# One causal convolution and two gated MLPs on one core: the first block's weight pieces, the convolution's end in halves, the last store in two

## The chip, the cores and the metric

One core of one Trainium2 chip runs the whole program. The time is that of the device for one execution, in microseconds; lower is better. The engines are TensorE (PE), VectorE (DVE), ScalarE (ACT), GpSimd (POOL) and SyncE (SP); each takes its own instructions in order and waits for the others by semaphores.

## The reference, cut to what matters

```python
B, S, D = 4, 4096, 192            # x; weight is [8 heads, 7 taps]
w = softmax(weight, axis=-1)      # per head; a head covers 24 channels
x_pad = zeros(6 tokens) ++ x      # causal
y0[b, s, c] = sum_k w[head(c), k] * x_pad[b, s + k, c]
# tokens = 16384, all float32
y1 = (sigmoid(y0 @ w_gate) * (y0 @ w_val)) @ w_out      # 192 -> 1536 -> 192
out = (relu(y1 @ w_in2) ** 2) @ w_out2                  # 192 -> 2048 -> 192
```

## The kernel before, in words

The tokens are cut into 32 blocks of 128 positions, each with the four batches: 512 columns. Channels lie on partitions: 128 "main" channels, and 64 "rest" channels of which two batches share a column group. Every float32 operand is split into a high part (rounded to the matrix format `fp32r`) and the low part left over, and a product is made of high x high, low x high and high x low. ScalarE makes the high parts, VectorE the low parts (GpSimd those of the second MLP's weights).

A block of the first MLP (`gated`) is 12 tiles of 128 hidden channels. On TensorE, per tile: `in1`, nine pairs of products (gate on the lower 64 rows, value on the upper) into `hp`, then `out1` of the tile three steps back, five pairs into `acc`. ScalarE takes the sigmoid (`activate`), VectorE the product with the value (`hidden`, `prod_done`), ScalarE its high part (`round_hi`), VectorE its low part (`rest_lo`, `lo1_done`), which `out1` waits for. In block 0 VectorE also runs the convolution of block 1, one tap a tile on both channel groups (`conv_tap`).

The weights come in pieces through four staging slots: SyncE loads piece n when the low part of piece n - 4 is done. Pieces 0 to 2 are the first halves of gate and value (the first three tiles of them split out), 3 the first third of `w_out`, 4 to 6 the second halves (first used at tile 6, `SECOND_HALF`), 7 and 8 the rest of `w_out`, 9 and on the second MLP's. `FIRST_AT` is the table, tile: pieces, by which ScalarE (`piece_hi`) and VectorE (`piece_lo`) take pieces 4 to 8 in block 0, in the tile ahead of that tile's sigmoid and product.

Block 0 has a head of its own. TensorE turns x by transposes (`turn_rest`, `turn_main`), with some products on zeros between (`idle`), and does five of the seven taps on the main channels as products with diagonals (`first_taps`); VectorE does the rest channels and two taps (`first_conv`), then adds the two. The result is split (`x0_high`, `x0_low`), and SyncE exchanges its halves between the lower and the upper partitions (`swap_first`) and spreads the rest (`spread_x0`). `first_tiles` does tiles 0 to 2 in three parts, by slices of the channels: own, spread, swapped.

The last block ends with transposes of the result back to token rows and a store in three DMAs (`store_last`).

Of the kernel before, what the change touches and what calls it, by code (L numbers as in the profile page):

```python
# [20 lines left out]
def conv_gated_squared_mlp(nc, x, weight, w_gate, w_val, w_out1, w_in2, w_out2, out):  # L21
# [16 lines left out]
    IDLE = (5, 1)  # L38
# [7 lines left out]
    with ExitStack() as ctx:  # L46
# [125 lines left out]
        hi2_done = sem("hi2_done")  # L172
        x0_hi = sem("x0_hi")
# [3 lines left out]
        turn_copied = sem("turn_copied")  # L177
        xT_copied = sem("xT_copied")
# [6 lines left out]
        w1_lo = sem("w1_lo")  # L185
        conv_step = sem("conv_step")
# [3 lines left out]
        lo2_done = sem("lo2_done")  # L190
        x0_lo = sem("x0_lo")
# [73 lines left out]

        def gate_of(j, t):
# [7 lines left out]
        HALVES = (slice(0, N // 2), slice(N // 2, N))  # L274

# [18 lines left out]
        FIRST_AT = {1: [4], 2: [5], 3: [6], 4: [7], 6: [8]}  # L294
# [6 lines left out]
        def _(sp):  # L301
# [24 lines left out]
            def swap_first():  # L326

                xs = x0_home(0).bitcast(F32)
                sp.wait_ge(x0_hi, 2)
                sp.dma_start(xs[lower, 2, :], xs[upper, 0, :]).then_inc(high_swapped, 16)  # L330
                sp.dma_start(xs[upper, 2, :], xs[lower, 0, :]).then_inc(high_swapped, 16)
                sp.wait_ge(x0_lo, 2)
# [48 lines left out]
            swap_first()  # L381
            load_x(2)
            for n in range(FIRST, PIECES1 + 6):
# [33 lines left out]
            sp.wait_ge(o_room, 16 * (NB + 3))  # L417
# [62 lines left out]
        def _(pe):  # L480
# [13 lines left out]
            def first_tiles():  # L494

                pe.wait_ge(x0_lo, 2)
# [701 lines left out]
```

## Time and profile before

| | us |
|---|---|
| median of 3 runs | 2347.14 |
| lowest, highest run | 2346.88, 2349.18 |
| profiled execution, its own time | 2347.37 |
| its span, first to last instruction | 2345.6 |
| TensorE busy in it | 2335.0 |
| VectorE busy | 1883.7 |
| ScalarE busy | 1277.0 |
| GpSimd busy | 149.6 |

The chain of work that ended last is TensorE's for 99% of the span, so the table is read from its side: what counts is where TensorE waits or runs below its full clock. In rows of a timeline a start is exact; busy times of neighbours on one engine overlap by some hundredths to a tenth, so the cost of an instruction in a row of them is the distance to the next start.

### The profile page before, as it was taken

What the parts mean: (1) busy time and instruction counts of PE and PEld (TensorE: products, weight loads), DVE (VectorE), ACT (ScalarE), POOL (GpSimd) and SP (SyncE); (2) the same over time, 40 slices, a digit from 0 to 9 for tenths busy, and PEclk for the clock granted to TensorE, in tenths of its full rate; (3) what the DMA queues carried; (4) which work ended last, traced back from release to release, by engine and by line L of the source; (5) the groups of instructions that cost most, each with busy time, mean ns of one, the idle gap of its engine ahead of it and who ended that gap; (6) DMA issues with size and microseconds to landing.
All of it is one profiled execution on the core that took longest, in us unless ns stands there. A gap on an engine that the chain in (4) does not pass through costs nothing.

```text
span 2345.6 us, 54325 instructions
## 1 busy us (share of the span) xinstructions
PE 2335.0 (100%) x20528; PEld 1926.1 (82%) x20528; DVE 1883.7 (80%) x3970; ACT 1277.0 (54%) x2348; POOL 149.6 (6%) x121
## 2 busy tenths in 40 slices
PE   8999999999999999999999999999999999999999
PEld 6888888888888888888888888888888888888887
DVE  7778788788788787887878878788787787887856
ACT  5545555455555455545555545555555554555556
POOL 1200000000000000000000000000000000000000
PEclk9999999999999999999999999999999999999999
DMA  6111111111110111111111111111111111111101
GB/s 165 43 32 41 35 47 42 31 47 29 47 49 25 47 29 49 47 25 47 33 45 47 29 45 40 36 47 42 32 47 29 47 45 29 47 29 49 41 19 37
DMA packets 93871, 99.28 MB, mean 42 GB/s; under 512 B 8784, under 2 KB 77904, under 8 KB 93840
## 3 DMA queue, kind: packets, MB, share of 16 engines
q1 hardware_dynamic: 93584, 98.27, 16.9%
q10 hardware_dynamic: 256, 0.59, 0.1%
q8 instruction: 20, 0.33, 0.1%
q14 instruction: 11, 0.09, 0.0%
HBM read 19.27 MB, written 12.58 MB: 14 GB/s over the span
## 4 chain that ended last, share of the span: by engine, by line
PE 99%; DVE 0%; DMA 0%; ACT 0%; issue 0%; SPq 0%; DVEq 0%; ACTq 0%
PE hp L490 55%; PE acc L539 26%; PE acc L547 17%; PE hp L491 1%; PE acc L540 0%; PE acc L548 0%; PE hp L635 0%; DMA stage<-in_moe_w_val_dram 0%; PE hp L610 0%; DVE w L950 0%; ACT xT L771 0%; PE hp L682 0%; ACT w L707 0%; DVE y L999 0%; DVE xs L956 0%
## 5 line engine op out<-in xcount | busy, mean ns | idle before, releaser
L490 PE MATMUL hp<-xs,w 64*128 64x512 f32 x5751 | 1396.6, 386 | 1.4 <-DVE xs L956 1.3
L491 PE MATMUL hp<-xs,w 64*128 64x512 f32 x5751 | 1396.5, 386 | 0.0
L490 PEld LDWEIGHTS hp<-xs,w 64*128 64x128 f32 x5751 | 1058.6, 184 | 228.6 <-DVE xs L956 1.6
L491 PEld LDWEIGHTS hp<-xs,w 64*128 64x128 f32 x5751 | 1058.6, 184 | 0.0
L943 DVE TENSOR_TENSOR lo<-hid_t,hi 128x512 fp32r<-128x512 f32 x896 | 613.4, 688 | 63.9 <-ACT hi L731 59.7
L761 ACT ACTIVATE act_t<-hp 128x512 f32<-128x512 f32 x383 | 229.5, 599 | 692.8 <-PE hp L490 689.0
L539 PE MATMUL acc<-hi,wo 64*128 64x512 f32 x1792 | 549.4, 386 | 3.2 <-DVE lo L943 3.2
L540 PE MATMUL acc<-hi,wo 64*128 64x512 f32 x1792 | 549.4, 386 | 0.0
L764 ACT ACTIVATE act_t<-hp 128x512 f32<-128x512 f32 x512 | 302.6, 598 | 186.1 <-PE hp L491 186.1
L539 PEld LDWEIGHTS acc<-hi,wo 64*128 64x128 f32 x1792 | 329.7, 184 | 74.0 <-issue 3.6
L929 DVE TENSOR_TENSOR hid_t<-hp,act_t 128x512 f32<-128x512 f32 x383 | 264.2, 690 | 156.1 <-ACT act_t L761 147.6
L731 ACT CAST hi<-hid_t 128x512 fp32r<-128x512 f32 x512 | 309.6, 611 | 73.4 <-DVE hid_t L933 73.4
L539 PE MATMUL acc<-lo,wo 64*128 64x512 f32 x896 | 346.2, 386 | 0.0
L547 PE MATMUL acc<-lo,wo 64*128 64x512 f32 x896 | 346.1, 386 | 0.0
L540 PE MATMUL acc<-lo,wo 64*128 64x512 f32 x896 | 346.1, 386 | 0.0
L547 PE MATMUL acc<-hi,wo 64*128 64x512 f32 x896 | 346.1, 386 | 0.0
L548 PE MATMUL acc<-lo,wo 64*128 64x512 f32 x896 | 346.1, 386 | 0.0
L548 PE MATMUL acc<-hi,wo 64*128 64x512 f32 x896 | 346.1, 386 | 0.0
L540 PEld LDWEIGHTS acc<-hi,wo 64*128 64x128 f32 x1792 | 329.7, 184 | 0.0
L933 DVE TENSOR_TENSOR hid_t<-act_t 128x512 f32<-128x512 f32 x256 | 176.2, 688 | 144.5 <-ACT act_t L764 142.5
L973 DVE STREAM_TRANSPOSE xT<-xin 32x128 f32<-32x128 f32 x960 | 258.4, 269 | 29.2
L983 DVE SCALAR_TENSOR_TENSOR y<-xT,taps,y 128x256 f32<-128x256 f32 (+1 forms) x379 | 246.2, 688 | 0.2
(105 smaller groups left out, 2157.2 us busy)
## 6 DMA issues: line engine op xcount, KB each, us to landing
xs<-xs SPq DMA_DIRECT2D x158, 256.0 KB, 3.8
xs<-y_rest SPq DMA_DIRECT2D x128, 128.0 KB, 3.0
out_dram<-stage SPq DMA_DIRECT2D x31, 384.0 KB, 2.6
xin<-in_x_dram SPq DMA_DIRECT2D x30, 384.0 KB, 3.3
moved<-y_parts SPq DMA_DIRECT2D x32, 128.0 KB, 2.2
moved<-z_parts SPq DMA_DIRECT2D x31, 128.0 KB, 2.2
stage<-in_moe_w_out_dram SPq DMA_DIRECT2D x7, 384.0 KB, 5.2
stage<-in_moe_w_in_dram SPq DMA_DIRECT2D x12, 128.0 KB, 2.8
```

Of the source, the lines that this page charges most:

```text
L490: low = pe.matmul(banks[:, 0, :], w[lower, wk, c], xs[lower, xk, :], start=s, stop=e)
L491: up = pe.matmul(banks[:, 1, :], w[upper, wk, c], xs[upper, xk, :], start=s, stop=e)
L539: pe.matmul(acc[:, 0, :], w[lower], v[lower], start=s, stop=e)
L540: mm = pe.matmul(acc[:, 2, :], w[upper], v[upper], start=s, stop=e)
L547: pe.matmul(acc[:, 1, :], rest_w[lower], v[lower], start=s, stop=e)
L548: mm = pe.matmul(acc[:, 3, :], rest_w[upper], v[upper], start=s, stop=e)
L731: act.copy(hi[:, t % RING, :], hid_t[:, t % 4, :]).then_inc(hi2_done, 1)
L764: act.activation(act_t[:, t % 2, :], hp[:, 2 * (t // 2 % 2) + t % 2, :], ACT.Relu) \
L929: dve.tensor_tensor(hid_t[:, t % 4, :], gate_of(j, t)[:, 1, :], act_t[:, t % 2, :], ALU.mult).then_inc(prod_done, 1)
L943: dve.tensor_tensor(lo[:, t % RING, :], hid_t[:, t % 4, :], hi[:, t % RING, :].bitcast(F32), ALU.subtract).then_inc(done, 1)
L973: dve.transpose(dst, src).then_inc(xT_ready, 1)
L983: dve.scalar_tensor_tensor(out=y, in0=src, scalar=w, in1=y, op0=ALU.mult, op1=ALU.add) \
```

## The change

- `FIRST_AT`: piece 4 is taken at tile 3, pieces 5 and 6 at tile 4, piece 7 at tile 5, piece 8 at tile 6.
- SyncE loads pieces 4 to 6 before the third x.
- The idle product between the two turns of the first x is left out.
- The first block's main channels are copied out of PSUM by halves of two batches; each half has its own five taps on TensorE (in two banks), its own sum, high part and low part. The first weight piece's low part stands ahead of the sums instead of behind them.
- ScalarE converts the later columns of pieces 0 to 2 before it copies the second x.
- The last store: batches 0 and 1 from SyncE, batches 2 and 3 from ScalarE.

```diff
-    IDLE = (5, 1)
+    IDLE = 5
...
-        FIRST_AT = {1: [4], 2: [5], 3: [6], 4: [7], 6: [8]}
+        FIRST_AT = {3: [4], 4: [5, 6], 5: [7], 6: [8]}
...
             def store_last(j):
-                to = out_v[j * P:(j + 1) * P, :, :]
-                sp.wait_ge(o_last, 1)
-                sp.dma_start(to[:, :, P:D], o_sb[:, :, P:D]).then_inc(o_room, 16)
-                for half in range(2):
-                    b = slice(half * (B // 2), (half + 1) * (B // 2))
-                    sp.wait_ge(turn_copied, half + 2)
-                    sp.wait_ge(o_last, half + 2)
-                    sp.dma_start(to[:, b, 0:P], o_sb[:, b, 0:P]).then_inc(o_room, 16)
+                sp.wait_ge(o_last, 2)
+                sp.wait_ge(turn_copied, 2)
+                sp.dma_start(out_v[j * P:(j + 1) * P, two(0), :], o_sb[:, two(0), :]).then_inc(o_room, 16)
...
             swap_first()
+            for n in range(FIRST, SECOND_HALF + 1):
+                load_piece(n)
             load_x(2)
-            for n in range(FIRST, PIECES1 + 6):
+            for n in range(SECOND_HALF + 1, PIECES1 + 6):
                 load_piece(n)
...
             def first_taps():
-                pe.wait_ge(xT_copied, 2)
                 pe.wait_ge(halo_ready, 1)
-                for k in range(PE_TAPS):
-                    pe.wait_ge(tap_square, k + 1)
-                    mm = pe.matmul(hp[:, 2, :].rearrange("p (b s) -> p b s", b=B), diagonals[:, k, :], xT[:, 0:B, k:k + P],
-                                   start=k == 0, stop=k == PE_TAPS - 1)
-                mm.then_inc(conv_part, 1)
+                for half, copied in enumerate(((half_copied, 1), (xT_copied, 2))):
+                    pe.wait_ge(*copied)
+                    for k in range(PE_TAPS):
+                        pe.wait_ge(tap_square, k + 1)
+                        mm = pe.matmul(part_of(half), diagonals[:, k, :], xT[:, two(half), k:k + P],
+                                       start=k == 0, stop=k == PE_TAPS - 1)
+                    mm.then_inc(conv_part, 1)
...
             turn_rest(0)
-            idle(IDLE[1])
...
             diagonal(0)
-            xT_copy(0, 1)
-            for k in range(1, PE_TAPS):
+            act.wait_ge(x_turned, 2)
+            first_x_copy(0).then_inc(half_copied, 1)
+            diagonal(1)
+            first_x_copy(1).then_inc(xT_copied, 1)
+            for k in range(2, PE_TAPS):
                 diagonal(k)
             first_hi(0, 0)
             act.wait_ge(conv_step, K)
             x0_rest_high()
             first_hi(1, 0)
-            act.wait_ge(conv_step, TAPS)
-            x0_high(0)
+            for half in range(2):
+                first_high(half)
             first_hi(2, 0)
+            for n in range(3):
+                first_hi(n, 1)
             act.wait_ge(halo_ready, 2)
             for n in range(2):
                 xT_copy(1, n)
-            for n in range(3):
-                first_hi(n, 1)
...
             turn_copy_last(NB - 1)
+            act.wait_ge(o_last, 3)
+            act.wait_ge(turn_copied, 3)
+            act.dma_start(out_v[(NB - 1) * P:NB * P, two(1), :], o_sb[:, two(1), :]).then_inc(o_room, 16)
...
                 for k in range(PE_TAPS + 1, K):
-                    tap(0, 0, k, K + k - 1)
-                dve.wait_ge(conv_part, 1)
-                dve.wait_ge(conv_step, TAPS - 1)
-                dve.tensor_tensor(main, main, hp[:, 2, :].rearrange("p (b s) -> p b s", b=B), ALU.add) \
-                   .then_inc(conv_step, 1)
+                    tap(0, 0, k, K + k)
                 first_lo(0, 0)
-                x0_low(0, 2)
+                dve.wait_ge(conv_step, TAPS)
+                for half in range(2):
+                    dve.wait_ge(conv_part, half + 1)
+                    y = y0[:, two(half), :]
+                    dve.tensor_tensor(y, y, part_of(half), ALU.add).then_inc(first_summed, 1)
+                for half in range(2):
+                    h, l = (x0_home(0)[:, a, HALVES[half]].rearrange("p (b s) -> p b s", s=P) for a in (0, 1))
+                    dve.wait_ge(*((x0_hi, 2) if half else (half_hi, 1)))
+                    dve.tensor_tensor(l, y0[:, two(half), :], h.bitcast(F32), ALU.subtract) \
+                       .then_inc(x0_lo if half else half_lo, 1)
                 first_lo(1, 0)
```

SyncE's and TensorE's waits for the first block's low part get a wait for the first half beside that for the whole (`half_hi`, `half_lo`). The number of PSUM bank for half 0 is 2 and for half 1 is 0 (`part_of`).

The order of ScalarE's instructions in block 0, from the sigmoid of tile 0 on. `w` casts of 768 columns are pieces 4, 5 and 6, the `act_t` rows are sigmoids and the `hi` rows high parts of hidden tiles. Before:

```order
L761 ACTIVATE act_t<-hp 128x512 [waits gate_ready]
L707 CAST w<-stage 128x768 [waits stage_loaded0]
L761 ACTIVATE act_t<-acc 128x512 [waits gate_ready]
L728 CAST hi<-hid_t 128x512 [waits prod_done]
L707 CAST w<-stage 128x768 [waits stage_loaded1]
L761 ACTIVATE act_t<-hp 128x512 [waits gate_ready,prod_done]
L728 CAST hi<-hid_t 128x512 [waits prod_done]
L707 CAST w<-stage 128x768 [waits stage_loaded2]
```

The same place of the changed kernel:

```order
L773 ACTIVATE act_t<-hp 128x512 [waits gate_ready]
L773 ACTIVATE act_t<-acc 128x512 [waits gate_ready]
L740 CAST hi<-hid_t 128x512 [waits prod_done]
L773 ACTIVATE act_t<-hp 128x512 [waits gate_ready,prod_done]
L740 CAST hi<-hid_t 128x512 [waits prod_done]
L719 CAST w<-stage 128x768 [waits stage_loaded0]
L773 ACTIVATE act_t<-hp 128x512 [waits gate_ready,prod_done]
L740 CAST hi<-hid_t 128x512 [waits prod_done]
L719 CAST w<-stage 128x768 [waits stage_loaded1]
L719 CAST w<-stage 128x768 [waits stage_loaded2]
```

The first wait for a slot's load (`stage_loaded0`) moved behind two sigmoids and two high parts; the other two stand together.

VectorE at the end of block 0's convolution. `y<-xT,taps` are taps, `y<-y,hp` the sum with TensorE's taps, `w<-stage,w` low parts of a weight piece, `xs<-y,xs` that of the result. Before:

```order
L992 TENSOR_SCALAR y<-xT,taps 128x512 [waits xT_copied]
L960 TENSOR_TENSOR y_rest<-y,y_rest 128x256 [waits x0_hi]
L983 SCALAR_TENSOR_TENSOR y<-xT,taps,y 128x512 [waits conv_step]
L999 TENSOR_TENSOR y<-y,hp 128x512 [waits conv_step,conv_part]
L950 TENSOR_TENSOR w<-stage,w 128x384 [waits w_hi]
L956 TENSOR_TENSOR xs<-y,xs 128x512 [waits x0_hi]
```

The same place of the changed kernel:

```order
L1020 TENSOR_SCALAR y<-xT,taps 128x512 [waits xT_copied]
L988 TENSOR_TENSOR y_rest<-y,y_rest 128x256 [waits x0_hi]
L1011 SCALAR_TENSOR_TENSOR y<-xT,taps,y 128x512 [waits conv_step]
L978 TENSOR_TENSOR w<-stage,w 128x384 [waits w_hi]
L1030 TENSOR_TENSOR y<-y,hp 128x256 [waits conv_part,conv_step]
L1030 TENSOR_TENSOR y<-y,hp 128x256 [waits conv_part]
L1034 TENSOR_TENSOR xs<-y,xs 128x256 [waits half_hi]
L1034 TENSOR_TENSOR xs<-y,xs 128x256 [waits x0_hi]
```

The piece's low part moved ahead of the sum, and sum and low part are two instructions of half the width each.

## Rows read from the trace of the kernel before

**Rows 1.** Waits of TensorE: who waited for whom, us in total, times, longest.
```profile
PE acc L539 <- DVE lo L943: 3.2, 1, 3.2
PE hp L490 <- DVE xs L956: 1.3, 1, 1.3
...
PE hp L603 <- DVE z L1044: 0.3, 1, 0.3
```
**Rows 2.** Stretch: length, busy and count of each engine, granted clock, DMA share, GB/s.
```profile
25.80:29.30 3.50, 3.50 (x18) 2.69 (x20) 3.50 (x7) 3.07 (x6) 0.00 (x0) 0.53 0.71 186
```
**Rows 3.** TensorE's timeline (start, us busy): tile 3, first outward, tiles 5, 6.
```profile
20.22 0.50 PE L490 MATMUL hp<-xs,w 64*128 64x512 f32 x1
...
25.80 0.59 PE L539 MATMUL acc<-hi,wo 64*128 64x512 f32 x1 [3.23 <-DVE lo L943]
...
31.88 0.39 PE L490 MATMUL hp<-xs,w 64*128 64x512 f32 x1
...
35.05 0.39 PE L490 MATMUL hp<-xs,w 64*128 64x512 f32 x1
```
**Rows 4.** ScalarE's timeline: the conversions of pieces 4 and 6.
```profile
22.63 0.83 ACT L707 CAST w<-stage 128x768 fp32r<-128x768 f32 x1 [3.19 <-DMA stage<-in_moe_w_val_dram]
...
26.09 0.84 ACT L707 CAST w<-stage 128x768 fp32r<-128x768 f32 x1
```
**Rows 5.** VectorE's timeline in block 0's tiles.
```profile
19.48 0.69 DVE L929 TENSOR_TENSOR hid_t<-hp,act_t 128x512 f32<-128x512 f32 x1 [1.00 <-ACT act_t L761]
...
25.57 0.74 DVE L980 TENSOR_SCALAR y<-xT,taps 128x512 f32<-128x512 f32 x2
...
28.29 1.14 DVE L983 SCALAR_TENSOR_TENSOR y<-xT,taps,y 128x512 f32<-128x512 f32 x2
29.35 0.95 DVE L917 TENSOR_TENSOR w<-stage,w 128x768 fp32r<-128x768 f32 x1
30.22 0.68 DVE L929 TENSOR_TENSOR hid_t<-hp,act_t 128x512 f32<-128x512 f32 x1
30.82 0.68 DVE L943 TENSOR_TENSOR lo<-hid_t,hi 128x512 fp32r<-128x512 f32 x1
```
**Rows 6.** GpSimd's low part of piece 9, and VectorE's instruction beside it.
```profile
39.06 1.29 POOL L446 TENSOR_TENSOR w<-stage,w 128x512 fp32r<-128x512 f32 x1 [35.64 <-ACT w L707]
...
39.47 1.43 DVE L943 TENSOR_TENSOR lo<-hid_t,hi 128x512 fp32r<-128x512 f32 x1
```
**Rows 7.** The head: idle product (chain), timelines of three engines, a late pair of halves.
```profile
4.46 0.43 PE hp L610
...
7.01 4.57 PE L635 MATMUL hp<-xT,hid_t 128*128 128x512 f32 x10 [0.68 <-ACT xT L771]
...
9.50 0.41 ACT L781 CAST y_rest<-y 128x256 fp32r<-128x256 f32 x1 [0.86 <-DVE y L983]
...
11.62 0.69 DVE L999 TENSOR_TENSOR y<-y,hp 128x512 f32<-128x512 f32 x1 [0.59 <-PE hp L635]
...
12.99 0.69 DVE L956 TENSOR_TENSOR xs<-y,xs 128x512 fp32r<-128x512 f32 x1 [0.21 <-ACT xs L778]
...
2341.13 0.76 DVE L1044 TENSOR_TENSOR z<-acc,acc_up 128x256 f32<-128x256 f32 x2 [0.40 <-ACT acc_up L814]
```
**Rows 8.** The tail: VectorE's last copy, SyncE's last issue, the page's ordinary stores.
```profile
2342.40 0.28 DVE L1052 COPY stage<-acc 128x128 f32<-128x128 f32 x1
...
2343.34 0.43 SPq L372 DMA_DIRECT2D out_dram<-stage  x1
...
out_dram<-stage SPq DMA_DIRECT2D x31, 384.0 KB, 2.6
```
**Rows 9.** Second block's exchange: SyncE's last issues, their landing, TensorE's first use.
```profile
48.21 3.20 SPq L342 DMA_DIRECT2D xs<-y_rest  x4
...
xs<-y_rest SPq DMA_DIRECT2D x128, 128.0 KB, 3.0
...
55.23 0.39 PE L490 MATMUL hp<-xs,w 64*128 64x512 f32 x1
```

More of the change, by code:

```diff
@@ L172, in conv_gated_squared_mlp @@
         hi2_done = sem("hi2_done")
+        half_hi = sem("half_hi")
         x0_hi = sem("x0_hi")
@@ L177, in conv_gated_squared_mlp @@
         turn_copied = sem("turn_copied")
+        half_copied = sem("half_copied")
         xT_copied = sem("xT_copied")
@@ L185, in conv_gated_squared_mlp @@
         w1_lo = sem("w1_lo")
+        first_summed = sem("first_summed")
         conv_step = sem("conv_step")
@@ L190, in conv_gated_squared_mlp @@
         lo2_done = sem("lo2_done")
+        half_lo = sem("half_lo")
         x0_lo = sem("x0_lo")
@@ L264, in turned_half, with part_of @@
             return hp[:, bank, 0:B * R].rearrange("p (b d) -> p b d", b=B)
+        def part_of(half):
+            return hp[:, 2 - 2 * half, 0:N // 2].rearrange("p (b s) -> p b s", s=P)
         def gate_of(j, t):
@@ L274, in conv_gated_squared_mlp, with two @@
         HALVES = (slice(0, N // 2), slice(N // 2, N))
+        def two(half):
+            return slice(half * (B // 2), (half + 1) * (B // 2))
         def turned_main(half):
@@ L328, in swap_first @@
                 xs = x0_home(0).bitcast(F32)
+                sp.wait_ge(half_hi, 1)
                 sp.wait_ge(x0_hi, 2)
@@ L331, in swap_first @@
                 sp.dma_start(xs[upper, 2, :], xs[lower, 0, :]).then_inc(high_swapped, 16)
+                sp.wait_ge(half_lo, 1)
                 sp.wait_ge(x0_lo, 2)
@@ L416, in _ @@
             store_last(NB - 1)
-            sp.wait_ge(o_room, 16 * (NB + 3))
+            sp.wait_ge(o_room, 16 * (NB + 2))
         @block.gpsimd
@@ L494, in first_tiles @@
             def first_tiles():
+                pe.wait_ge(half_lo, 1)
                 pe.wait_ge(x0_lo, 2)
@@ L675, in _ @@
             pe.wait_ge(zeroed, 1)
-            idle(IDLE[0])
+            idle(IDLE)
             pe.wait_ge(heads, 8)
             turn_rest(0)
-            idle(IDLE[1])
             pe.wait_ge(soft, 8)
@@ L772, in xT_copy, with first_x_copy, first_high @@
                     "p (g s) -> p g s", s=P)).then_inc(xT_copied, 1)
+            def first_x_copy(half):
+                b = two(half)
+                return act.copy(xT[:, b, HALO:HALO + P], acc[:, 0, HALVES[half]].rearrange("p (b s) -> p b s", s=P))
+            def first_high(half):
+                act.wait_ge(first_summed, half + 1)
+                act.copy(x0_home(0)[:, 0, HALVES[half]].rearrange("p (b s) -> p b s", s=P), y0[:, two(half), :]) \
+                   .then_inc(x0_hi if half else half_hi, 1)
             def diagonal(k):
@@ L825, in turn_copy_last @@
                     act.wait_ge(turned, half + 2)
-                    act.copy(o_sb[:, half * (B // 2):(half + 1) * (B // 2), 0:R], turned_main(half)[0]) \
+                    act.copy(o_sb[:, two(half), 0:R], turned_main(half)[0]) \
                        .then_inc(turn_copied, 1)
@@ L1051, in turn_add_last @@
                     dve.wait_ge(turned, half + 2)
-                    dve.tensor_copy(o_sb[:, half * (B // 2):(half + 1) * (B // 2), R:P], turned_main(half)[1]) \
+                    dve.tensor_copy(o_sb[:, two(half), R:P], turned_main(half)[1]) \
                        .then_inc(o_last, 1)
```

6 lines of the change are left out of this document (3 added, 3 removed).

## The prediction

> **What bounds the kernel now.** I read the views in this order: busy time on the page, the waits of TensorE, the stretches, then the timelines of the engines around each wait. The page says TensorE is busy 2335.0 of 2345.6 us. So a change pays only where TensorE stands still or runs at half clock. The waits of TensorE [rows 1] show where: 3.2 us once, before the first outward product (it waits for the low part of hidden tile 0), 1.3 us before the first inward product, and in the 2260 us after the first 70 nothing over 0.3 us. The 3.2 us have a tail: in the stretch from 25.8 to 29.3 us the granted clock is 0.53 [rows 2], half of its 2.4 GHz level, after the only idle stretch of that length. TensorE's own rows price both together [rows 3]. Tile 3's inward product starts at 20.22 and tile 5's at 31.88; tile 6's comes 35.05 - 31.88 = 3.17 us later, which is an undisturbed step of 14 pairs (9 inward, 5 outward). Two undisturbed steps after 20.22 would be 26.56. The hole therefore costs 31.88 - 26.56 = 5.3 us: the 3.2 of waiting, and 2.1 of the half clock behind it.
>
> Who made the hole is in ScalarE's rows [rows 4]: it stood 3.19 us for the DMA of weight piece 4, and only then, at 22.63, converted it. Behind that conversion stand the sigmoid of tile 1 and the high part of tile 0, and behind those VectorE's low part of tile 0, which TensorE wants. Nothing needed the piece itself yet: it is first used at tile 6.
>
> **The tile phase.** The change lets ScalarE and VectorE take piece 4 at tile 3 (was 1), pieces 5 and 6 at tile 4 (were 2 and 3), piece 7 at tile 5 (was 4); piece 8 stays at tile 6. SyncE also asks for pieces 4 to 6 ahead of the 384 KB of the third x. I count from T, the start of VectorE's product for tile 0 (19.48 before [rows 5]). ScalarE now does two sigmoids and two high parts before it wants piece 4, at about T + 2.4. Even a transfer that lands no earlier than now (22.6) is then two microseconds late at most on an engine with slack: its product needs the conversion only at T + 5. Piece 6 was converted at 26.09 with no wait before it [rows 4], so it too has landed by then, and it is wanted on VectorE at about T + 9. So the 3.2 us wait goes, and the half clock with it, since no other idle stretch is that long. Plus 5.3.
>
> What is late next is VectorE. Its steps, as distances between starts [rows 5]: product 0.60, low part 0.60 (the same width), a pair of taps 28.29 to 29.35 = 1.06 (the first pair 0.74), a 768-wide piece 29.35 to 30.22 = 0.87; I take the outward pieces, of the same size, at 0.87 too. From T: products 0 and 1 end at 1.20; low 0 waits for the high part (0.69 + 0.61, about 1.35) and ends at 1.95; first taps 2.69; product 2 3.29; low 1 3.89; taps 4.95; piece 4 5.82; product 3 6.42; low 2 7.02; taps 8.08; pieces 5 and 6 9.82; product 4 is there at 9.82 + 0.69 = 10.51. TensorE starts tile 3 at T + 0.74 (20.22 - 19.48), tile 4 at 3.91, tile 5 at 7.08 and wants tile 6 at 10.25, which needs product 4 and pieces 4 to 6. That is a new wait of 0.3. Tile 7 is wanted at 13.73 (product 5 at 13.64), tile 8 at 16.90 (product 6 at 16.77): no wait, and no room. From tile 7 on a step holds at most one piece, and VectorE keeps up.
>
> One cost comes from GpSimd. While it makes the low part of piece 9 (39.06, 1.29 us), VectorE's low part beside it takes 1.43 in place of 0.68 [rows 6]. Before, there was slack for those 0.75. Now that work falls at about T + 14.8, when VectorE does taps and piece 8 and TensorE has under 0.1 us of room. If it stretches piece 8, tile 8 waits another 0.65; if taps are not stretched, nothing. No row decides it; I charge 0.4, and keep 0 and 0.65. Tile phase: minus 0.7 (0.3 to 1.0).
> The Trainium skill (GPSIMD Engine Reference, Specifications) says GpSimd's SBUF interface is shared with VectorE and contends with VectorE instructions that have two SBUF inputs. Row 39.47 agrees, with its 1.43 us. By that rule taps and the subtraction of piece 8 are both open to it, which would make it the 0.65.
>
> **The head.** Two edits. The idle product after the first turned x stands 0.43 us on the chain before the tap weights are spread [rows 7]. Without it the product that spreads the tap weights starts at up to 0.43 earlier; I take 0.35, since it also waits for VectorE's softmax, which cannot be far behind. VectorE's convolution of the rest starts that much earlier. TensorE's idle time there gets shorter, not longer, so the clock has no reason to fall.
>
> Then the halves. Before, VectorE was free at 11.03 and waited 0.59 for the five taps on TensorE (7.01, 4.57 us) [rows 7]; sum, high part and low part of 512 columns followed one another until 12.99 + 0.69 = 13.68. Now the taps on TensorE start after half a copy: 7.01 - 0.35 - 0.2 = 6.5. Each half has ten products of half the width, so the total stays 4.6 unless the weight load of each limits it; half 1 ends at 11.1, or 11.6 at worst. VectorE is free at 10.68 and fills with one 384-wide low part, 0.5 (estimated between the 512- and 768-wide rows): 11.2. Two half sums from PSUM take 0.76 (the row at 2341.13 has two of 128x256): 11.95. The high half 0 takes 0.41 (9.50 row) from 11.58, so it is ready at 12.0. Then two low halves of 0.42 with the second cast between: 12.84. Against 13.68 that is 0.84. A second instruction per step costs its fixed part, but the overlap more than pays it. What is next late: the exchanges of x (the rest's spread and the halves' swaps). SyncE starts them 0.35 earlier at most, so part 1 and 2 of the first tiles, reached 0.85 earlier, may wait 0 to 0.5. I count 0.85, bounds 0.35 to 1.05.
>
> **The tail.** The store of the last block was three DMAs, the last issued at 2343.34, 2.3 us before the span ends; its data was ready when VectorE's last copy ended, 2342.40 + 0.28 = 2342.68 [rows 8]. Now one DMA of batches 0 and 1 goes from SyncE and one of 2 and 3 from ScalarE at 2342.7. That looks like 0.6 saved. But the first 128 KB no longer leave at 2342.32: all 384 KB start together, and the ordinary store of that size takes 2.6 us to land [rows 8]. 2342.7 + 2.6 is 2345.3, with 0.3 behind it the same end as now. I take 0.1, bounds -0.3 and +0.5.
> The Trainium skill (DMA: Bandwidth & Descriptors, Specifications) says that transfers under 512 B per descriptor fall below line rate; the parts stored before were 256 and 512 B long and are now 768 B. By that rule the tail would gain nearer to 0.5, as in rival (c); no row compares the two lengths for one size.
>
> **Sum.** 5.3 + 0.85 + 0.1 - 0.7 = 5.6 us (5.55, rounded). From the profiled execution, 2347.37, that is 2341.8; the median shown is 0.23 lower, so 2341.5. The step in the order of x against weights costs nothing: the third x is transposed in block 1 only.
>
> **The rivals.**
> (a) VectorE becomes the bound for longer. For it: the list above has no room at tiles 6, 7 and 8. Two stretches of 0.75 by GpSimd (pieces 9 and 10), both before a wanted product, and the second block's exchange late. The last four issues of that exchange ran from 48.21 to 51.41, the last of them about 50.6, and land in 3.0: about 53.6, against its use at 55.23 [rows 9], so 1.6 of slack. With both stretches VectorE's last tap comes some 1.5 us later, counted from TensorE's tiles, and the slack is used up; 0.3 more at worst. Together 0.3 + 0.65 + 0.75 + 0.3 = 2.0 of new waits in place of 0.7: gain 5.3 + 0.85 + 0.1 - 2.0 = 4.25, time 2342.9. Against it: after tile 6 VectorE has no more pieces of its own, so a step of 2.3 us stands against TensorE's 3.17 and it catches up.
> (b) The head gives little: exchanges or the DMAs of the second x bind. Gain 5.3 + 0.35 - 0.7 + 0.1 = 5.05, time 2342.1; with the tail at -0.3, 2342.5.
> (c) Better than forecast: VectorE's steps fit, the stretch misses, the tail gains 0.5. 5.3 + 1.05 + 0.5 - 0.3 = 6.55, time 2340.6.
> (d) The change doesn't do what it says: the wait only moves to tile 4, where pieces 5 and 6 now stand together before a sigmoid. T is about 19.48 - 0.85 = 18.6. It would take a landing of piece 6 after T + 8.5, about 27, against 26.09 at the latest now. A wait of some 3 us there, with its half clock, gives back all 5.3: time 2346 to 2347, no change.
> (e) Slower, by the same mechanism carried further: if piece 6 lands later than about 27 + 5.6 - 2.1 = 30.5, the wait with one half-clock tail (2.1) costs more than all that is gained, and each microsecond more is a microsecond of loss; over 0.2% slower needs a landing after 35, time 2352. Speaking for it: the six issues now follow the swaps on SyncE's queue without a pause. Against: with the third x ahead of them piece 6 had still landed by 26.09 [rows 4].
>
> **How the numbers follow.** Forecast 0.60 (2340.9 to 2342.3), (c) 0.12, (a) 0.14, (b) 0.08, (d) 0.04, (e) 0.02. The likeliest time is 2341.5. For 8 in 10 the range goes from (c) less a little to (a) with the spread of the runs, which is 2.3 us and lies upward: 2340.0 to 2344.2. A measurement tells about 0.2% from no change, 4.7 us, so the line is at 2342.4. Below it: the forecast but for a twentieth of chance for its upper edge and run spread (0.55), (c) 0.12, half of (b) 0.04: 0.71. Slower: (e), 0.02. The rest, 0.27, is the same.
>
> **What would show it.** TensorE's wait before its first outward product gone and the granted clock 1.00 from 22 to 30 us; the first inward product at 12.9 (was 13.73); tile 6's inward product 0.3 us late and tile 8's up to 0.7; low part of tile 0 near 20.5. It is wrong if ScalarE waits for a DMA over 1 us at tile 4, if the clock falls in the first 40 us, or if the last store lands more than 3 us after its issue.

## The result and the profile after

| | before | changed |
|---|---|---|
| median of 22 runs each | 2347.22 us | 2344.43 us |
| lowest, highest | 2346.23, 2351.30 | 2342.59, 2346.46 |
| profiled execution, its own time | 2347.37 | 2345.01 |
| its span | 2345.6 | 2343.2 |

The ratio is 0.9981, with a 95% interval of 0.9975 to 0.9987: 0.19% faster, give or take 0.06%, where 0.24% was forecast. A gain is there; whether it is over 0.2% is not settled by it. From the median that the forecast began with, 2347.14, the ratio makes 2342.7 (2341.3 to 2344.1), inside the range of 2340.0 to 2344.2 and 1.2 above the forecast; the plain median of all runs lies 0.2 above the range. The two medians in the table are only 2.8 us (0.12%) apart, because the times of the kernel before lie in heaps some 2 us apart and its median is here in the lowest one; in the four later groups of its runs the median was 2347.57 to 2349.53, and the changed kernel, run once more (c4_same), had 2344.13 and a ratio of 0.9980. The gain is smaller than forecast, and the traces say where.

Waits of TensorE in the changed kernel, us in total, times, longest; to be held against [rows 1]:

```profile
PE hp L622 <- DVE lo L1167: 1.5, 1, 1.5
PE hp L501 <- DVE xs L1034: 0.8, 1, 0.8
PE hp L648 <- ACT xT L789: 0.5, 1, 0.5
PE hp L501 <- DVE hid_t L957: 0.3, 1, 0.3
PE hp L615 <- DVE z L1077: 0.3, 1, 0.3
PE hp L501 <- issue: 0.3, 1, 0.3
```

The 3.2 us are gone. The same stretch as in [rows 2] (length, busy and count of each engine, granted clock, DMA share, GB/s):

```profile
25.80:29.30 3.50, 3.50 (x34) 2.91 (x32) 3.50 (x7) 2.82 (x6) 0.00 (x0) 1.00 0.54 161
```

The granted clock is 1.00 where it was 0.53, and TensorE does 34 instructions where it did 18.

TensorE's timeline: the first inward product, the starts of tiles 3, 5 and 6, then tile 9 and the second block, which waited (start, us busy, idle before, releaser):

```profile
15.12 0.46 PE L501 MATMUL hp<-xs,w 64*128 64x512 f32 x1 [0.80 <-DVE xs L1034]
...
21.57 0.50 PE L501 MATMUL hp<-xs,w 64*128 64x512 f32 x1
...
28.06 0.39 PE L501 MATMUL hp<-xs,w 64*128 64x512 f32 x1
...
31.33 0.50 PE L501 MATMUL hp<-xs,w 64*128 64x512 f32 x1
...
41.54 0.49 PE L501 MATMUL hp<-xs,w 64*128 64x512 f32 x1 [0.32 <-DVE hid_t L957]
...
52.80 0.46 PE L501 MATMUL hp<-xs,w 64*128 64x512 f32 x1 [0.29 <-issue]
```

Three marks split the difference of the spans: the first inward product, the start of VectorE's `z_parts` addition in the last block, and the end.

| | before | changed | difference |
|---|---|---|---|
| head: start to first inward product | 13.73 | 15.12 | +1.39 |
| middle: from there to `z_parts` | 2326.31 | 2322.65 | -3.66 |
| tail: from there to the end | 5.60 | 5.47 | -0.13 |
| span | 2345.6 | 2343.2 | -2.4 |

So the middle gained, less than the 4.6 (5.3 - 0.7) of the sum; the tail gave its 0.1; and the head, which was to give 0.85, lost 1.4. VectorE's and ScalarE's rows show no longer work of their own there; TensorE's taps took 2 us more:

```profile
7.09 6.57 PE L648 MATMUL hp<-xT,hid_t 128*128 128x256 f32 x20 [0.51 <-ACT xT L789]
```

Expected were 4.6 us for them, as the ten whole ones took [rows 7]. Two of their weight loads, of the same form, one early and one late:

```profile
8.08 0.34 PEld L648 LDWEIGHTS hp<-xT,hid_t 128*128 128x128 f32 x1
...
11.99 0.19 PEld L648 LDWEIGHTS hp<-xT,hid_t 128*128 128x128 f32 x1
```

The taps ran at about half their rate until about 11.2 us and at the full rate after it, yet the granted clock of these stretches reads 1.00. (The trace has no record of the clock before 11.18 us; the section on why it came out so comes back to this.) That was the first open question; the second was where 1 us of the middle went.

### The profile page after: what moved, and what is told of

It is laid out like the page before. It is cut to its first block, busy times and chain, and to the rows that moved or that the text cites. A ratio compares the mean times of both kernels' runs of the same rounds, so it can differ in the third digit from the quotient of the medians.

```text
span 2343.2 us, 54349 instructions
## 1 busy us (share of the span) xinstructions
PE 2336.0 (100%) x20537; PEld 1998.0 (85%) x20537; DVE 1885.2 (80%) x3972; ACT 1277.9 (55%) x2350; POOL 151.2 (6%) x121
## 4 chain that ended last, share of the span: by engine, by line
PE 99%; DVE 0%; ACT 0%; issue 0%; ACTq 0%; DVEq 0%
PE hp L502 52%; PE acc L552 24%; PE acc L560 16%; PE hp L501 4%; PE acc L551 2%; PE acc L559 1%; PE hp L648 0%; DVE y L1011 0%; PE acc L501 0%; ACT L896 0%; DVE lo L971 0%; PE acc L638 0%; PE hp L694 0%; DVE z L1077 0%; DVE hid_t L957 0%
```

## The experiments

Theories on the head. I: without the idle product TensorE is left with a gap and works slower. H: twenty products of half the width cost TensorE more than ten whole ones. F: TensorE must be kept filled between the turns and the taps. C: the rate at which TensorE works in the first 11 us is a matter of the execution, not of the kernel. Theories on the middle: the late exchange and the stretches by GpSimd (rival (a)), or VectorE's two pieces at tile 4. All ratios are to the kernel before, with their 95% intervals. "First" is the first inward product, "middle" the second row of the table above.

### a1_idle_back: the idle product between the turns put back

```diff
             turn_rest(0)
+            idle(1)
```

> The changed kernel with the one idle product between the two turns of the first x put back. In the changed kernel's trace the weight loads of the taps take 0.34 us until 11.1 us and 0.19 after it, while in the kernel before they take 0.19 from the start: TensorE ran at half clock there. Theory I: leaving out the idle product did that. Then here the loads take 0.19 from the first tap, the twenty half-width products take 4.3 to 4.6 us in place of 6.57, the first inward product starts at 12.9 to 13.3 (15.1 in the changed kernel) and the time is about 2.0 us under the changed kernel, near 2342.5. Rival H: products of half width keep TensorE slow whatever stands ahead of them; then the taps take 6.5 us here too and the time is the changed kernel's plus up to 0.35. Rival C: the level at the start is chance; then some runs of both kernels show each, and the spread of the times (3.9 us in 22 runs) stays.

Ratio 0.9976 (0.9967 to 0.9985). In the trace the taps again began at half rate, until about 9.5 us; first 14.45. Theory I, as an account of the half rate, falls.

### b1_no_idle: the kernel before, with only the idle product taken out

```diff
             turn_rest(0)
-            idle(IDLE[1])
```

> The kernel before with only that idle product left out. Theory I: its ten full-width tap products start at half clock, at 0.85 us each in place of 0.43, until about 11.2 us, so they end some 2 us later and the first inward product starts near 15.4 (13.73 before); time about 2 us over the kernel before, 2349. Rival H (the half width did it): loads of 0.19, the head 0.35 earlier, time 2346.9. Rival C: a mixture of both.

Ratio 0.9997 (0.9988 to 1.0006). Its ten whole taps took 4.57 us at the full rate, from 6.50 on; first 13.23, so the idle product by itself is worth 0.50 against the trace of before and 0.33 against e1_before_same below (0.35 charged). Theory I falls a second time.

### b2_table: the kernel before, with only the new table

```diff
-        FIRST_AT = {1: [4], 2: [5], 3: [6], 4: [7], 6: [8]}
+        FIRST_AT = {3: [4], 4: [5, 6], 5: [7], 6: [8]}
```

> The kernel before with only the table of tiles changed (piece 4 at tile 3, pieces 5 and 6 at tile 4, piece 7 at tile 5), SyncE's order left with the third x ahead of the pieces. Theory: the hole was the place of ScalarE's wait, not the time of the landing. The wait of 3.2 us and the half clock after it go, tile 6 starts 0.3 late, GpSimd's low parts cost 0.3 and the second block's exchange up to 0.3: 5.3 - 0.9 = 4.4 us gained, 2342.8. Rival: the landings behind the third x are too late at tile 4; then ScalarE waits there for a DMA and TensorE at tile 6, and half or more of the gain is missing: 2345 or more.

Ratio 0.9987 (0.9978 to 0.9995), middle 2323.03 (2326.31 before), first 13.69. One line of numbers gives 3.3 us of span. Piece 4 is loaded behind the third x here, as before, and ScalarE does wait for pieces 4 and 6, by 0.81 and 0.73 us; but TensorE waits for nothing over 0.7 us after its first inward product. The place in the table made the hole, not the landing. The 4.4 us that were expected are not reached: about 1 us is missing here as in the changed kernel.

### a2_whole_taps: the changed kernel, taps on TensorE whole, idle product back

```diff
             turn_rest(0)
+            idle(1)
...
-                for half, copied in enumerate(((half_copied, 1), (xT_copied, 2))):
-                    pe.wait_ge(*copied)
...
+                pe.wait_ge(half_copied, 1)
+                pe.wait_ge(xT_copied, 2)
...
+                mm.then_inc(conv_part, 2)
```

> The changed kernel with the idle product back and TensorE's five taps over all four batches at once again (into one bank), the copy, sum, high and low parts still by halves. If the half-width products cost nothing at full clock, this is a1_idle_back within 0.2 us, or up to 0.3 slower since the taps start after the second half copy and the sum waits for all of them at 11.8. If the halves on TensorE limit themselves by weight loads, this one is faster by 0.3 or more.

Ratio 0.9993 (0.9984 to 1.0002), with a median of 2347.28: 3 us over a1 (2344.27) and the changed kernel (2344.43). Its trace shows one reason; it is of an execution of 2345.34, the second shortest of eleven, so what the others lost beyond that is not shown. The copy of x is still in halves, so the whole taps wait for both copies, 1.23 us. TensorE had just worked at the full rate, and soon behind this gap the loads take 0.34; this time the granted clock says it (first row TensorE, then weight loads, then two stretches as above):

```profile
7.09 0.67 PE L648 MATMUL hp<-xT,hid_t 128*128 128x512 f32 x1 [1.23 <-ACT xT L790]
...
7.60 0.19 PEld L648 LDWEIGHTS hp<-xT,hid_t 128*128 128x128 f32 x1 [0.24 <-ACT hid_t L798]
8.20 0.34 PEld L648 LDWEIGHTS hp<-xT,hid_t 128*128 128x128 f32 x1 [0.41 <-issue]
...
7.00:9.00 2.00, 1.91 (x3) 0.82 (x4) 1.89 (x5) 1.12 (x4) 0.00 (x0) 0.71 1.10 240
9.00:11.00 2.00, 2.00 (x4) 0.92 (x3) 1.93 (x4) 0.82 (x2) 0.00 (x0) 0.50 1.10 276
```

So whole taps behind a copy in halves lose here, by their wait and by the half clock that follows it (first 15.19). Theory H itself falls with c3 and d1 below, whose twenty half products took 4.6 us.

### c1_fill: idle products between the turns and ahead of the taps

```diff
             turn_rest(0)
+            idle(1)
...
             turn_main(0)
+            idle(2)
```

> The changed kernel with TensorE's gaps in the head filled: the one idle product between the two turns of x back, and two idle products before the taps. In six traces so far TensorE's taps began at full clock in the three kernels with the head of the kernel before (with and without the idle product, 4.57 us for the ten tap products) and at half clock in the three with the changed head (5.6 to 6.6 us), and the times of one kernel lie in heaps up to 4 us apart. Theory C (which level the head gets is chance of the execution, the idle product does not set it): the times spread here as in the changed kernel, 2342.6 to 2346.5. Rival F (the level follows TensorE's gaps before the taps, 0.3 and 1.1 us in the changed kernel): with the gaps filled the taps run at full clock in every execution and the times stay within 1 us of 2342.9.

Ratio 0.9982 (0.9973 to 0.9991); the half rate lasted to about 9.1, first 14.24. TensorE was busy in all of 5 to 9 us and had the half rate all the same, and the times spread from 2342.52 to 2346.02. Theory F falls.

### c4_same: the changed kernel once more, nothing changed

> The changed kernel as it is, once more. Theory C: this execution may show the taps at either level (4.6 us in all at full clock with the first inward product near 13, or 6.6 us and 15.1 as in the first trace), the times of one kernel lie between 2342.6 and 2346.5 again. Rival (the level is fixed by the kernel): the taps take 6.6 us again and the first inward product starts at 15.1.

Ratio 0.9980 (0.9971 to 0.9989). The half rate lasted to about 9.7 instead of 11.2 and the first inward product came at 14.41 instead of 15.12: the same program, 0.7 us apart in its head. Middle 2322.51. This is the first direct sign for theory C.

### c2_table_spread: one piece a tile

```diff
-        FIRST_AT = {3: [4], 4: [5, 6], 5: [7], 6: [8]}
+        FIRST_AT = {3: [4], 4: [5], 5: [6], 6: [7], 7: [8]}
...
-            gated(0, None, pieces_at={**FIRST_AT, **SECOND_AT0})
+            gated(0, None, pieces_at={**FIRST_AT, **SECOND_AT0, 7: [8, 9]})
```

> The changed kernel with pieces 4, 5, 6, 7 and 8 at tiles 3, 4, 5, 6 and 7, one a tile (piece 8 and piece 9 both fall to ScalarE at tile 7). Theory: VectorE's two pieces at tile 4 make the wait of 0.3 us at tile 6; here it is gone, tiles 7 and 8 have 0.9 us of room on VectorE, and piece 8 meets GpSimd's low part at tile 7. Tile 9's wait of 0.3 may grow by as much; the second block's exchange is as late as before. Gain 0.2 to 0.4 over the changed kernel. Rival: loads 12 to 14 wait for piece 8, go out 3 us later, and the exchange behind them on SyncE's queue with them; then block 1 starts 0.5 or more late and nothing is gained.

Ratio 0.9980 (0.9971 to 0.9989), and not what was expected: it was to relieve VectorE before tile 6, but tile 6 itself needs piece 6, whose low part is now the last thing VectorE does for it:

```profile
32.56 0.47 PE L501 MATMUL hp<-xs,w 64*128 64x512 f32 x1 [1.70 <-DVE w L945]
```

The middle is 2323.25, 0.6 to 0.7 worse than in the changed kernel and c4_same: of the 1.7 about 1.0 comes back, because the later waits vanish. Of these two tables the one with two pieces at tile 4 is the better.

### c3_short_pool: GpSimd's low parts of pieces 9 and 10 cut to 32 of 512 columns

```diff
-                    nc.gpsimd.tensor_tensor(l, staged(n, a, b), h.bitcast(F32), ALU.subtract).then_inc(w2_lo, 1)
+                    if n in (PIECES1, PIECES1 + 1):
+                        s, h, l = staged(n, a, a + 32), h[:, 0:32], l[:, 0:32]
...
+                    nc.gpsimd.tensor_tensor(l, s, h.bitcast(F32), ALU.subtract).then_inc(w2_lo, 1)
```

> The changed kernel where GpSimd makes the low parts of pieces 9 and 10 over 32 of the 512 columns only (the rest is zero; this leaves work out). Theory: GpSimd's work stretched VectorE's taps beside it (2.18 us for a pair at 38.71 in place of 1.14) and a low part (1.19 for 0.68), and that made the waits of 0.3 us at tile 9 and 0.3 us at block 1's start. Here the taps take 1.14, tile 9 waits under 0.1, the exchange goes out 1.5 us earlier against TensorE's tiles, and 0.8 to 1.2 us are gained over the changed kernel. Rival: the exchange's own seven microseconds set block 1's start; then only tile 9's 0.5 comes back.

Here is GpSimd at work in the changed kernel, and what VectorE does meanwhile:

```profile
35.74 2.50 POOL L457 TENSOR_TENSOR w<-stage,w 128x512 fp32r<-128x512 f32 x1 [32.32 <-ACT w L719]
38.93 1.67 POOL L457 TENSOR_TENSOR w<-stage,w 128x512 fp32r<-128x512 f32 x1 [0.69 <-ACT w L719]
...
32.86 1.01 DVE L945 TENSOR_TENSOR wo<-stage,wo 128x512 fp32r<-128x512 f32 x2
...
36.06 1.02 DVE L945 TENSOR_TENSOR wo<-stage,wo 128x512 fp32r<-128x512 f32 x2
...
37.60 1.19 DVE L971 TENSOR_TENSOR lo<-hid_t,hi 128x512 fp32r<-128x512 f32 x1
38.71 2.18 DVE L1011 SCALAR_TENSOR_TENSOR y<-xT,taps,y 128x512 f32<-128x512 f32 x2
40.81 0.68 DVE L957 TENSOR_TENSOR hid_t<-hp,act_t 128x512 f32<-128x512 f32 x1
```

And with GpSimd's work cut, the same place in the tiles:

```profile
36.30 0.69 DVE L978 TENSOR_TENSOR lo<-hid_t,hi 128x512 fp32r<-128x512 f32 x1
36.90 1.15 DVE L1018 SCALAR_TENSOR_TENSOR y<-xT,taps,y 128x512 f32<-128x512 f32 x2
37.96 0.70 DVE L964 TENSOR_TENSOR hid_t<-hp,act_t 128x512 f32<-128x512 f32 x1
```

The low part goes from 1.19 back to 0.69 and the pair of taps from 2.18 to 1.15: 1.5 us, the amount that rival (a) had (2 x 0.75). Not all of VectorE's work beside GpSimd was stretched: piece 8's low part at 36.06 took 1.02, as long as piece 7's at 32.86 with GpSimd idle. With the work cut TensorE does not wait at tile 9, and SyncE's exchange of the second block starts 22.68 us after VectorE's product of tile 0 (42.23 - 19.55), where it is 24.23 in c4_same (44.33 - 20.10). Ratio 0.9978 (0.9969 to 0.9987), and a median of 2343.42, 0.7 under c4_same's of the same rounds. Its middle is 2322.51, no shorter than c4_same's, because this execution has a wait of its own for the first block's spread:

```profile
12.82 0.47 PE L508 MATMUL hp<-xs,w 64*128 64x512 f32 x1 [0.22 <-issue]
15.85 0.49 PE L508 MATMUL hp<-xs,w 64*128 64x512 f32 x1 [0.65 <-DMA xs<-y_rest]
```

From the first inward product to VectorE's product of tile 0 it took 6.73, against 5.69 in c4_same. Without this 1.0, the middle is 1.0 shorter than c4_same's; counted by TensorE alone, from the start of tile 3 to that of the second block, it is 30.13 (20.29 to 50.42) against 31.11 (20.85 to 51.96). This is how rival (b)'s mechanism, the exchange binding behind an earlier head, looks when it happens: the spread took 3.3 us from issue to landing, 2.4 in d1_x_ahead; why is not shown. And the head of this execution was at the full rate: taps 6.51 to 11.07, first 12.82.

### d1_x_ahead: the third x ahead of the weight pieces, as before

```diff
             swap_first()
-            for n in range(FIRST, SECOND_HALF + 1):
-                load_piece(n)
             load_x(2)
-            for n in range(SECOND_HALF + 1, PIECES1 + 6):
+            for n in range(FIRST, PIECES1 + 6):
                 load_piece(n)
```

> The changed kernel with the third x asked for ahead of pieces 4 to 6 again. Prediction's claim: the order costs and gives nothing, since piece 4 is wanted at T + 2.4 at the earliest. From the first inward product to the end the same 2322.6 us as the changed kernel within 0.2, same time within 1 us. Rival (the landings matter): in the kernel before with the table alone the same distance is 2323.0 and the second block starts 1.1 us later from its tile 11; then ScalarE waits for piece 4 or 5 here, and it is 0.4 us longer.

Ratio 0.9977 (0.9968 to 0.9986), middle 2322.76 against 2322.51 and 2322.65: 0.1 to 0.25 longer, and as much lies between the middles of kernels that differ in the head or the tail alone (2322.27 in c1_fill to 2322.65). The order is not without a trace: ScalarE waits 0.94 and 0.55 us for pieces 4 and 6 here, and for no DMA at these tiles in the changed kernel. But this wait has slack behind it, and TensorE does not feel it:

```profile
21.98 0.84 ACT L717 CAST w<-stage 128x768 fp32r<-128x768 f32 x1 [0.94 <-DMA stage<-in_moe_w_val_dram]
```

So the first half of the rival came true and the second did not. This execution too had the full rate, and is the cleanest view of the head of the changed kernel (the edit starts only after it): the first ten half taps in 2.40 us, first 12.99, VectorE's product of tile 0 at 18.69 (19.48 in [rows 5]).

```profile
6.97 2.40 PE L646 MATMUL hp<-xT,hid_t 128*128 128x256 f32 x10 [0.51 <-issue]
...
12.99 0.47 PE L499 MATMUL hp<-xs,w 64*128 64x512 f32 x1 [0.80 <-DVE xs L1032]
```

### d2_gpsimd_takes: GpSimd takes the low parts of pieces 7 and 8

```diff
-            if n < PIECES1:
+            if n <= SECOND_HALF:
...
-                        piece_lo(n)
+                        if n <= SECOND_HALF:
+                            piece_lo(n)
```

> The changed kernel with the low parts of pieces 7 and 8 made by GpSimd, idle until 35 us, in place of VectorE (1.8 us of VectorE's work in tiles 5 and 6). Theory: VectorE's backlog is what delays tiles 7 to 9 and the second block's exchange. Then tiles 7 to 9 start without a wait, the exchange goes out 1 to 1.5 us earlier against the tiles, block 1 starts without a wait, and from the first inward product to the end it is 2321.5 to 2321.9 (2322.6 in the changed kernel): 0.7 to 1.1 us gained. Rival: GpSimd takes two microseconds for each piece and stretches VectorE's work beside it by as much as it takes off; then nothing is gained or 0.5 lost.

Ratio 0.9980 (0.9971 to 0.9989), middle 2323.23, 0.6 to 0.7 worse. That is what the rival expected. The edit takes 1.9 us of work off VectorE at the place that has no room, and gives as much and more back in stretched instructions. GpSimd's row first, then VectorE's pair of taps (1.14 alone), then TensorE at tile 7:

```profile
28.43 6.66 POOL L457 TENSOR_TENSOR wo<-stage,wo 128x512 fp32r<-128x512 f32 x4 [25.01 <-ACT wo L719]
...
31.85 2.66 DVE L1011 SCALAR_TENSOR_TENSOR y<-xT,taps,y 128x512 f32<-128x512 f32 x2
...
35.17 0.49 PE L501 MATMUL hp<-xs,w 64*128 64x512 f32 x1 [0.78 <-DVE hid_t L957]
```

### d3_old_tail: the changed kernel with the old last store

```diff
-                sp.wait_ge(o_last, 2)
-                sp.wait_ge(turn_copied, 2)
-                sp.dma_start(out_v[j * P:(j + 1) * P, two(0), :], o_sb[:, two(0), :]).then_inc(o_room, 16)
...
+                sp.dma_start(to[:, :, P:D], o_sb[:, :, P:D]).then_inc(o_room, 16)
...
+                    sp.dma_start(to[:, b, 0:P], o_sb[:, b, 0:P]).then_inc(o_room, 16)
```

> The changed kernel with the last store in three DMAs from SyncE again. From VectorE's sum of the last block's rest to the end of the span the kernel before took 5.56 us and the changed one 5.43 to 5.49 in three traces. Theory (the bytes leave no earlier): 5.55 here, a difference of 0.1, and nothing to be seen in the times. Rival (the longer rows and the second queue give what the issue time promised): over 0.3 us longer here.

Ratio 0.9980 (0.9971 to 0.9989). From `z_parts` to the end it takes 5.60 here and before, 5.47 in the changed kernel and 5.48 in c4_same: 0.12 to 0.13 for the new store.

### e1_before_same: the kernel before once more, nothing changed

> The kernel before once more, nothing changed, to see its head in another execution. Theory C (TensorE's rate at the start of a program is a matter of the execution, not of the kernel's head): its ten full-width tap products take between 4.6 us (all loads at 0.19 us, as in its first trace) and up to 8 us, and the first inward product starts between 13.7 and 17; over the rounds its times lie in the same two heaps as before, 2346.2 to 2347.7 and 2348.8 to 2352.1. Rival (the old head is always at the full rate, and the halves are what lost it): 4.57 us and 13.73 again, to a tenth. Ratio 1.000 by both, within 0.0009.

Ratio 1.0002 (0.9993 to 1.0011). Taps 4.57 us at the full rate, first 13.56, span 2345.4, middle 2326.28: the trace of before repeats, which is nearer to the rival (13.73 again) than to theory C. No old head at half rate was caught; its times, 2346.43 to 2351.12, lie in heaps as before.

## Why it came out as it did, point by point

**The hole: right.** Tile 3 starts at 21.57 and tile 5 at 28.06 in the changed kernel: 6.49 us for two steps, 11.66 before. 5.17 of the 5.3 are there by tile 5, the clock stayed at its upper level, and b2_table shows that the table alone does it. ScalarE waits for no DMA at tiles 3 and 4, and for under 1 us with the old order of loads (b2, d1), so rivals (d) and (e) fall.

**The tile phase: the right mechanism, sized at 0.7 where it was 1.7.** The sum of the steps after tile 3, each against its like in the trace before, gives 0.14 at tile 4 and 0.10 at tile 6 (0.3 charged for both), then 0.14, 0.05, 0.51 and 0.16 at tiles 7 to 10 and 0.45 at block 1, with 0.16 spread over the rest. The list of VectorE's steps held well up to tile 8: counted from VectorE's product of tile 0 (20.82), tile 6 starts at 10.51, where 10.51 was worked out, tile 7 at 13.82 (13.73) and tile 8 at 17.04 (16.90). The step that failed is the charge for GpSimd. The row at 39.47 had one low part stretched by 0.75, so one stretch of 0.4 was put in, at tile 8, for piece 9 alone. There were two instructions stretched, one beside piece 9 and one beside piece 10: the low part by 0.5 and the pair of taps by 1.0. Their cost fell at tile 9, and it carried on to the exchange of the second block. The trace of before had the second stretch too, beside GpSimd's piece 10:

```profile
42.23 1.29 POOL L446 TENSOR_TENSOR w<-stage,w 128x512 fp32r<-128x512 f32 x1 [1.88 <-ACT w L707]
...
42.48 1.59 DVE L943 TENSOR_TENSOR lo<-hid_t,hi 128x512 fp32r<-128x512 f32 x1
```

The sum charged nothing for it. c3_short_pool shows what it all cost: without GpSimd's work both stretches are gone and 1.0 us with them. So of the 1.7, GpSimd made 1.0 (0.4 charged), tiles 4 and 6 0.24 (0.3 charged), and about 0.45 lies in small pieces for which nothing was charged; 0.19 of it at tiles 7 and 8, the rest has no cause on record. This was rival (a), at 1.7 of its 2.0. The Trainium skill (GPSIMD Engine Reference, Specifications) leaves the taps open to contention, since they read two tensors of SBUF; the traces agree for the taps, with 2.18 for a pair that takes 1.14 alone. Piece 8's low part, which by the same rule was open to it and made the 0.65 of the range, was not stretched (1.02 beside GpSimd, 1.01 without).

**The head: right at the first inward product where TensorE works at its full rate, not foreseen that it may not.** At the full rate the steps came out nearly as worked: taps from 6.51 to 11.07 in c3 (6.5, 11.1), the first inward product at 12.82 in c3 and 12.99 in d1 (12.84). Of the 0.74 to 0.91 gained there, the idle product gives 0.33 to 0.50 (b1 against e1 and before) and the halves 0.24 to 0.41 (c3 and d1 against b1). One step later the two traces part: VectorE's first product is 0.79 earlier than before in d1 (0.84), but 0.07 later in c3 (19.55 against 19.48), where TensorE waited for the spread. The forecast had put that wait at 0 to 0.5, and it was 1.0; d1's gain is one execution's.

In the profiled execution of the changed kernel TensorE began at half rate, and its first inward product came 2.1 to 2.3 us later than in these two. The sentence "the clock has no reason to fall" missed the question: nothing fell. The idle products at the start took this in the changed kernel, and the same in all fourteen traces:

```profile
1.53 2.50 PE L622 MATMUL hp<-lo 128*128 128x512 f32 x5 [1.53 <-DVE lo L1167]
```

The weight load of the one idle product behind them, in e1_before_same:

```profile
4.04 0.34 PEld L610 LDWEIGHTS hp<-lo 128*128 128x128 f32 x1
```

A load of 0.34 us is what a2_whole_taps shows at a granted clock of 0.50, and 0.19 what all traces show later at 1.00. So TensorE begins at its lower level, 1.2 GHz, in all fourteen, and what differs is when it rises. The trace's own records of the granted clock say the same: in each trace the first record starts at the rise, and before its first record the view prints 1.00. The first record starts at 4.44 us in a2 (which fell again at 7.86), 4.71 in b1, 5.07 in d1, 5.14 in c3 and e1, 5.40 in b2 and 5.52 in before; and at 9.08 in c1, 9.51 in a1, 9.68 in c4, 9.81 in d3, 10.16 in c2, 10.29 in d2 and 11.18 in the changed kernel. Seven rose before the taps, seven in the middle of them.

Up to the early rises TensorE does the same in both groups. The products that spread the tap weights start at 4.52 or 4.53 in b1, c3, d1, the changed kernel, c2, c4, d2 and d3; they are 0.68, 0.89 and 0.85 us busy in the first three, and 1.01 or 1.02 in the other five. With the idle product ahead of them they start at 4.81 or 4.82, with 0.92, 0.75 and 0.87 in before, e1 and b2, and 1.02 in a1 and c1; a2, which rose first, starts them at 4.67, with 0.61. Two rows of these products, of the kernel before without its idle product:

```profile
4.52 0.68 PE L681 MATMUL hp<-soft_w,act_t 8*128 8x7 f32 x4
```

and of the changed kernel:

```profile
4.52 1.01 PE L694 MATMUL hp<-soft_w,act_t 8*128 8x7 f32 x4
```

With the idle product four of six traces rose early, without it three of eight. The executions part before TensorE comes to the halves, the taps or the later fillers, so these are not what holds the rate down, and theory C stands; I, H and F each have a trace against them. What decides between an early and a late rise is not shown. It stays open, too, whether the odds are the same for both kernels. All four traces with the old head rose early, of ten with the new one three. If the odds were equal, such a split would come up 3.5 times in 100 (35 of 1001 ways to place the four). If they are not, nothing in this study shows by what.

**The tail: right.** 0.12 to 0.13 gained, 0.1 forecast. Counted from `z_parts`, the last store is issued 0.63 earlier (2.67 after it, 3.30 before), and only a fifth of that comes through. That fits the forecast's reason, that all 384 KB now leave together; no run shows the reason apart. The last data are ready at 2340.13 + 0.28, and the two issues stand at 2340.24 and 2340.44:

```profile
2340.24 0.38 SPq L381 DMA_DIRECT2D out_dram<-stage  x1
...
2340.44 0.42 ACTq L938 DMA_DIRECT2D out_dram<-stage  x1
```

The Trainium skill (DMA: Bandwidth & Descriptors, Specifications) puts transfers under 512 B below line rate. The gain nearer to 0.5 that the forecast drew from it did not come: d3_old_tail has the old row lengths and one issue more, and takes 0.12 to 0.13 longer.

**The order of the third x: right.** No cost, 0.25 at most. It took off ScalarE a wait of 0.94 us that TensorE did not feel.

**The signs.** None of the three signs of being wrong came: no DMA wait of ScalarE over 1 us at tile 4, no fall of the clock in the first 40 us, and the span ends 2.8 us after the last store's issue. They had no place for a clock that begins low.

**The sum, mended.** 5.3 - 1.7 + 0.8 + 0.1 = 4.5 at the full rate, with the head as in d1; with the head as in c3 it would be 3.6. d1_x_ahead, which differs from the changed kernel by 0.1 to 0.25 alone, has a span of 2341.2 against 2345.6 and 2345.4: 4.2 to 4.4. The fastest runs of all, 2342.29 of the changed kernel and 2346.23 of the one before, are 3.9 apart. A late rise comes on top: 1.4 to 2.3 us at the first inward product in the two executions of the changed kernel against c3 and d1. The runs in the table of the result spread over 5.1 us before and 3.9 after, as much as the change itself gives. That the time of the rise makes this spread is likely in part and not shown. Of 130 runs of the kernel before (one more, of 6889 us, is left out), 53 are under 2348, 32 between 2348.7 and 2349.7 and 45 from 2350.5 up, and both of its traces are of the lowest heap. The highest lies some 4 us up, more than a late rise cost in any trace, so something else may be in it. The variants of the changed kernel, a2 aside, lie between 0.9976 and 0.9982, inside each other's intervals: none beats it.

## What to carry to other kernels

A weight piece that is needed later should not stand, on an in-order engine, ahead of work that is needed now: one line of a table was most of the gain (3.3 us), since the conversion of a piece nobody needed yet held the sigmoid behind it. It can also come too late: with piece 6 one tile later still, TensorE waited 1.70 us. When such a move takes the slack out of an engine, price every instruction on it that runs beside each of GpSimd's, and not only the one row that was read first. And before a term of a tenth of a per cent in a kernel's first 15 us is believed, measure the same program twice, and see in each trace where the clock rises.

## What the runs showed of the hardware

- In all fourteen traces TensorE begins at its lower clock level, and rises at 4.44 to 5.52 us in seven and at 9.08 to 11.18 in seven, behind the same work. For the time before its first record of the clock the view prints 1.00; the length of a load of fixed form shows the level there, 0.34 us for 128x128 at the lower and 0.19 at the upper. Two executions of one program, the changed kernel and c4_same, were 0.7 us apart at the first inward product; between an early and a late rise it is up to 2.3.
- GpSimd and VectorE slow each other: a low part of 512 columns goes from 0.68 to 1.19, a pair of taps from 1.14 to 2.18 or 2.66, and GpSimd's own instruction from 1.29 to 2.50. It does not befall every pair that overlaps: piece 8's low part took 1.02 with and 1.01 without GpSimd beside it. In c3_short_pool GpSimd's first instruction of 32 columns took 1.44, beside that same low part of VectorE, and its next 0.52; whether the neighbour or a start-up made the first so long is not shown.
